# One raw-weight buffer fewer, an earlier GpSimd subtraction and later ScalarE weight copies, in an attention and two-MLP kernel

**Profile.** How to read it: one execution, slowest core, us unless ns; L and a number is a source line. 1 busy time by engine, 2 the same in 40 slices (tenths; PEclk the granted TensorE clock), 3 DMA queues, 4 the chain that set the end, 5 groups by cost and what they waited for, 6 DMA issues and landing times.

```text
span 1440.9 us, 22757 instructions
## 1 busy us (share of the span) xinstructions
PE 1285.6 (89%) x7944; PEld 1046.2 (73%) x7944; DVE 1153.5 (80%) x2332; ACT 773.8 (54%) x1480; POOL 338.0 (23%) x296
## 2 busy tenths in 40 slices
PE   5777778698998799789999989989999999999999
PEld 3444444576676677677877768877888999989898
DVE  8999998789999998999898999854675454555544
ACT  4676763566676455565664666633354444444432
POOL 3433420112122241122151231320113020121210
PEclk7898989999999899999999999999999999999999
DMA  7899991455657655756664665541354343333342
GB/s 254 308 333 340 321 333 58 149 205 191 208 177 240 214 199 173 258 202 231 237 229 143 234 220 202 197 152 60 114 170 147 125 143 128 120 126 120 117 154 81
DMA packets 113939, 274.34 MB, mean 190 GB/s; under 512 B 29345, under 2 KB 29346, under 8 KB 113826
## 3 DMA queue, kind: packets, MB, share of 16 engines
q1 hardware_dynamic: 102066, 225.68, 46.3%
q10 hardware_dynamic: 10368, 42.47, 7.8%
q0 software_dynamic: 1392, 4.73, 1.0%
HBM read 229.58 MB, written 42.73 MB: 189 GB/s over the span
## 4 chain that ended last, share of the span: by engine, by line
PE 48%; DVE 41%; issue 5%; DMA 2%; ACT 2%; POOL 1%; SPq 0%; ACTq 0%; DVEq 0%
PE Big L696 19%; DVE top L1043 17%; DVE wk L1055 16%; PE Big L679 11%; PE Sp L679 7%; DVE ex L1062 4%; PE Sp L723 2%; DMA wf<-in_weights 2%; PE Tp L627 2%; PE Tp L650 1%; PE Sp L735 1%; PE Tp L644 1%; DVE nmx L1050 1%; PE Tp L754 1%; DVE st L1141 1%
## 5 line engine op out<-in xcount | busy, mean ns | idle before, releaser
L696 PE MATMUL Big<-wr,hh 128*128 128x512 f32 x1152 | 366.0, 399 | 0.0
L679 PE MATMUL Big<-uh,wr 128*128 128x256 f32 (+1 forms) x1336 | 308.2, 321 | 18.4 <-ACT hh L911 16.5
L1043 DVE MAX8 top<-wk 128x8 f32<-128x576 f32 x432 | 304.6, 746 | 0.0
L679 PEld LDWEIGHTS Big<-uh,wr 128*128 128x128 f32 x1336 | 228.0, 194 | 38.2 <-issue 30.0
L696 PEld LDWEIGHTS Big<-wr,hh 128*128 128x128 f32 x1152 | 220.4, 191 | 42.5
L696 PE MATMUL Big<-wr,hl 128*128 128x512 f32 x576 | 240.3, 417 | 4.6 <-DVE wr L1194 4.4
L1055 DVE MATCH_REPLACE8 wk<-top,wk 128x576 f32<-128x576 f32 x288 | 211.6, 742 | 0.0
L679 PE MATMUL Big<-ul,wr 128*128 128x256 f32 (+1 forms) x668 | 209.0, 313 | 0.0
L463 POOL TENSOR_TENSOR hl<-hf,hh 128x256 fp32r<-128x256 f32 (+1 forms) x111 | 93.3, 841 | 491.9 <-ACT hh L911 491.9
L627 PE MATMUL Tp<-ident,ex 128*128 128x128 f32 x720 | 119.8, 296 | 75.8 <-DVE ex L1062 65.0
L627 PEld LDWEIGHTS Tp<-ident,ex 128*128 128x128 f32 x720 | 88.6, 150 | 119.9 <-issue 81.9
(11 more groups left out here) (134 smaller groups left out, 1875.7 us busy)
## 6 DMA issues: line engine op xcount, KB each, us to landing
wf<-in_weights SPq DMA_DIRECT2D x200, 512.0 KB, 4.1
wr<-w_low SPq DMA_DIRECT2D x222, 256.0 KB, 4.2
sc<-in_weights SPq DMA_DIRECT2D x56, 512.0 KB, 3.3
sc<-sc_ahead ACTq DMA_DIRECT2D x36, 576.0 KB, 5.4
w_low<-wr SPq DMA_DIRECT2D x32, 512.0 KB, 6.5
sc_ahead<-U ACTq DMA_DIRECT2D x18, 576.0 KB, 5.1
sc_ahead<-un ACTq DMA_DIRECT2D x9, 576.0 KB, 4.2
sc_ahead<-yb ACTq DMA_DIRECT2D x9, 576.0 KB, 6.2
```

The costliest lines, as they stand in the source:

```text
L679: last = nc.tensor.matmul(hidden(n), a[:, kd * P:(kd + 1) * P], x[:, kd, 0:P * SIZE[p]], start=(kd == 0 and j == 0), stop=(kd == KD - 1 an ...
L696: last = nc.tensor.matmul(Ac[:, j, :], a[:, n % 2, j * P:(j + 1) * P], w, start=(f == 0 and m == 0), stop=(f == KF - 1 and m == 2))
L1043: nc.vector.max(top[:, s % RING, r, :], src).then_inc(s_top, 1)
```

**Old kernel.**

| | us |
|---|---|
| median of 3 runs | 1442.71 (1439.76 to 1443.55) |
| profiled execution, its own time | 1442.71 |
| its span in the trace | 1440.9 |
| PE busy | 1285.6 (89%) |
| VectorE (DVE) busy | 1153.5 (80%) |
| ScalarE (ACT) busy | 773.8 (54%) |
| GpSimd (POOL) busy | 338.0 (23%) |
| chain that ended last | PE 48%, DVE 41%, issue 5%, DMA 2%, ACT 2%, POOL 1% |

**Computes.**

```python
scores = scale * np.matmul(q, k.transpose(0, 1, 3, 2))
kth = np.partition(scores, -32, axis=-1)[..., -32:-31]
scores = np.where(scores >= kth, scores, -1000000000.0)
attn = softmax(scores); x = heads_to_rows(attn @ v)       # (4, 576, 512)
u = x + np.real(np.fft.fft(np.fft.fft(x, axis=1), axis=2))
x = u + np.maximum(norm(u) @ w_ch1, 0.0) @ w_ch2           # first MLP, 512 -> 2048 -> 512
x = x + np.maximum((norm(x) * g_ln) @ w_ch1b, 0.0) @ w_ch2b  # second MLP
```

**Patch.**

- `wf` has two raw buffers in place of three; the loads, their semaphore counts and the waits that free a buffer follow from that.
- GpSimd's subtraction for an even tile `j` waits until the mask of pair `j/2` is done (`s_masked`), and no longer until the `nmx` of the next pair is done (`s_negmax`).
- Outside the first seven-unit slot, ScalarE's `highs(n)` (the weight copies `high_2(n + 1)` and `high_1(n + 2)`) move from before `y_out`, the second Fourier piece and `x_back` to the end of the slot.

```diff
-WFS = 3
-        wf = sb("wf", [P, WFS, 2, DM])
+        wf = sb("wf", [P, 2, 2, DM])
...
-            return n % WFS if n < UP else (n - UP) % RAWS
+            return n % 2 if n < UP else (n - UP) % RAWS
...
-            for j in range(WFS):
+            for j in range(2):
                 sp.dma_start(wf[:, j, :, :], w_raw[j]).then_inc(s_wraw[j], 16)
...
                 sp.wait_ge(s_wlow, j + 1)
-                if j + WFS < 2 * KF:
-                    sp.dma_start(wf[:, j % WFS, :, :], w_raw[j + WFS]).then_inc(s_wraw[j % WFS], 16)
+                if j + 2 < 2 * KF:
+                    sp.dma_start(wf[:, j % 2, :, :], w_raw[j + 2]).then_inc(s_wraw[j % 2], 16)
...
-                if n >= WFS:
-                    sp.wait_ge(s_w2h, n - WFS + 1)
+                if n >= 2:
+                    sp.wait_ge(s_w2h, n - 1)
...
             def weights_low(j):
                 if j % 2 == 0:
-                    pool.wait_ge(s_negmax, j // 2 + 2)
+                    pool.wait_ge(s_masked, j + 2)
                 pool.wait_ge(s_whigh, j + 1)
                 r = j % WRING
-                pool.tensor_tensor(wr[:, r, :, 1, :], wf[:, j % WFS, :, :], wr[:, r, :, 0, :].bitcast(f32),
+                pool.tensor_tensor(wr[:, r, :, 1, :], wf[:, j % 2, :, :], wr[:, r, :, 0, :].bitcast(f32),
                                    ALU.subtract).then_inc(s_wlow, 1)
...
                 if s < TILES:
                     x_out(s)
-                if s != START[0]:
-                    for n in units_at(s):
-                        highs(n)
                 for n in closing_at(s):
...
                 for n in units_at(s):
+                    if s != START[0]:
+                        highs(n)
                     if UP <= n + 2 < NUNITS:
                         w1_high(n + 2)
```

More of the change, by code:

```diff
@@ L316, in raw_buffer @@
         def raw_buffer(n):
-            return n % WFS if n < UP else (n - UP) % RAWS
+            return n % 2 if n < UP else (n - UP) % RAWS
         def raw(n):
             r = raw_buffer(n)
-            if r < 2 or n < UP:
+            if r < 2:
                 return wf[:, r, :, :]
@@ L328, in raw_times @@
         def raw_times(n):
-            split = sum(j % WFS == raw_buffer(n) for j in range(2 * KF))
-            return 16 * (split + sum(raw_buffer(m) == raw_buffer(n) for m in range(n + 1)))
+            first = KF if raw_buffer(n) < 2 else 0
+            return 16 * (first + sum(raw_buffer(m) == raw_buffer(n) for m in range(n + 1)))
         def pairs_before(b, i):
@@ L938, in weights_high @@
             def weights_high(j):
-                act.wait_ge(s_wraw[j % WFS], 16 * (j // WFS + 1))
+                act.wait_ge(s_wraw[j % 2], 16 * (j // 2 + 1))
                 if j >= WRING:
                     act.wait_ge(s_wst[j % WRING], 16 * (j // WRING))
-                nc.scalar.activation(wr[:, j % WRING, :, 0, :], wf[:, j % WFS, :, :], ACT.Copy).then_inc(s_whigh, 1)
+                nc.scalar.activation(wr[:, j % WRING, :, 0, :], wf[:, j % 2, :, :], ACT.Copy).then_inc(s_whigh, 1)
             def w1_high(n):
```

**Estimate beforehand.** The prediction took VectorE as the bound between 25 and 200 us, with no slack later to absorb a late start. It summed 1442.7 + 17 - 4 to about 1456 us, range 1448 to 1463.

**After the run.** Change in run time: +1.5%.

The changed kernel takes 1461.63 us, the median of 4 runs (1460.74 to 1468.54), against 1441.24 us (1439.38 to 1443.55) of the kernel before. The ratio is 1.0154, with a 95% interval of 1.0124 to 1.0186. The profiled execution took 1469.69 us, span 1467.9, so its trace shows some 6 us more than the usual difference. Of all executions behind the medians of this document one, 3028.67 us, fell in a slower state; it is of the kernel with the copies moved alone, whose ratio is taken without it, and whose median without it is 1442.35 in place of 1442.48.

What follows compares the result with a forecast made beforehand.

Steps and rivals of the forecast that it cites:

- the main cause: In the 25 to 200 us stretch, GpSimd's earlier subtractions hold VectorE's `nmx`, +17 us, all on the path.
- the second part: ScalarE's weight copies move behind the store of x, releasing it earlier: 3 to 5 us given back.
- First step: Between 25 and 200 us VectorE, busy 174.49 of 175 us, sets the pace; later stages have no slack for lateness.
- Second step: GpSimd's earlier subtraction holds `nmx` from 110.85 to about 112.0, some 1.1 us, in each of 16 pairs: +17 us.
- 0.24 us behind the mask: GpSimd's start-up after the mask ends at 109.47; its first subtraction would run from about 109.7 to 112.05.
- `nmx` is too small to be held: Rival: `nmx` doesn't need what GpSimd holds, nothing collides, earlier store of x gives 6 us: 1437; faster 0.09.
- Third step: Copies behind the store of x may give back 3 to 5 us; the lost third buffer costs 0 to 2.
- the copy is later too: With the third buffer lost, loads start one copy later, but the copy is later too: 0 to 2 us.

**Why the prediction had the main cause right and the second part with the wrong sign.**

**The main cause.** The change makes the kernel 20 us slower (1441.24 to 1461.63, ratio 1.0154), and two thirds of it come from one line: GpSimd's subtraction now starts when a pair's mask ends, so VectorE's next small `nmx` (the negated row maximum, once for each pair of tiles) is issued while GpSimd is still busy and takes 1.09 to 1.10 us in place of 0.17. With that wait changed alone the kernel took 1456.11 us against 1442.73. That the overlap does it, and not GpSimd's earlier start in itself, is shown by the run that kept the early start and issued `nmx` 1.33 us later, after GpSimd's end: 1438.59 us against 1442.22, with `nmx` back at 0.16. (Some 2 us of that are a gain of its own, 0.13 us in each of 16 pairs.)

**First step: VectorE sets the pace up to 200 us, and what it loses stays.** Right, nearly in full. With the wait changed alone the last `nmx` of that stage started 14.88 us late; at the last of the 72 pairs it was 12.16 us, and by the medians 13.4 us arrived at the end.

**Second step: `nmx` is held to about 1.1 us in each of 16 pairs, +17 us.** Right in mechanism, a little high in size. `nmx` did take 1.09 us, but the forecast booked the whole of it and not its growth: it took 0.17 before, so it grew by 0.93 us, and 16 times 0.93 is 15. The forecast also let GpSimd start 0.24 us behind the mask. That lag had been counted from the start of `nmx`; from its end (110.85 + 0.17 = 111.02) it was 0.07, and behind the mask it is 0.08. The Trainium skill, in "SBUF — State Buffer", section "Who interferes with whom", says that VectorE and GpSimd share one pair of SBUF ports, that a `tensor_scalar` able to use both reads takes it, that an instruction with at most one SBUF input outside such modes does not, and that whoever comes second waits for the whole instruction of the other. The traces agree: `nmx`, two elements wide, ended 0.03 us behind GpSimd's instruction, and MAX8 beside it kept 1.41 us for two. The forecast took the price from a mask instruction and left open whether `nmx` is too small to be held. The trace of before could have settled that: nine later `nmx` took 0.25 to 1.14 us, this one beside two GpSimd additions that began at 442.15 and took 2.52 us together.

```profile
442.30 1.14 DVE L1050 TENSOR_SCALAR nmx<-top 128x2 f32<-128x2 f32 x1
```

**Third step: moving ScalarE's copies behind the store of x gives back 3 to 5 us, and the lost buffer costs 0 to 2, entered in the sum as -4.** This is the step that failed: together the two parts cost 4 to 5 us. (The sum entered the gain alone; the 0 to 2 us are not in it.) The forecast priced the two parts one by one and added them. One by one the prices are near nothing: the move alone took 1442.48 us and the two buffers alone 1443.92, against 1442.73. Together, with GpSimd's old wait, they took 1447.92 (ratio 1.0007 to 1.0054).

The link is `high_2`, ScalarE's second copy of a weight tile, which frees its raw buffer. With three buffers the load of a raw tile does not wait for the latest `high_2`. With two it does, and the move puts that `high_2` at the end of the slot, so the load goes out only then: from 300 to 940 us 65 of 100 loads were held for that copy, against 3 of 99 before, 7 with the move alone and 11 with two buffers alone. One of them was issued at 591.99, behind a copy that began at 591.35. `high_1`, the first copy, finds it missing in the next slot, and behind `high_1` now stand the copy to pT (the transposed probabilities) and the exponentials, which TensorE and VectorE need: TensorE idled 3.79 us and VectorE 4.08, and the next pair's `nmx` fell 3.75 us further behind. TensorE's waits for pT went from 9.6 to 28.0 us between 240 and 940 us. With `high_2` alone put back in its old place, two buffers and a late `high_1` kept, and GpSimd's old wait, the kernel took 1439.67 us against 1442.22, and those waits were 10.1. The forecast's "the copy is later too" was true of the copy that uses the load and overlooked the copy that lets it go.

**Why the wait that did shrink paid nothing.** With the copies moved and three buffers, ScalarE's wait for loads fell from 55.1 to 30.1 us and that of the weight loads for x from 14.1 to 6.5, with no gain in time (ratio 0.9998). These waits were hidden, as the forecast half said: VectorE is busy 651 of the 700 us there, and TensorE's wait for its masked tiles grew from 32.1 to 39.0 us. To count 3 to 5 us of them was too much.

**The sum.** By the medians the wait brings 13.4 us and the other two parts together 5.2, in all 18.6; against the 1442.73 us of the 25 later executions of the kernel before, the changed kernel's 1461.63 is 18.9 more. Against its own 1441.24 it is 20.4, and by the ratio 22, with an interval of 18 to 27. So there may be no remainder, and the cause of a true one is open. The profiled execution, slower than the median of its kernel by 8 us, lost 11.3 us between the 18th and the last pair; the trace with both parts and GpSimd's old wait lost 7.0. That the forecast of 1456 us is what the wait alone measured (1456.11) is chance: its own price for the wait alone was 17 us, about 1460, and the -4 that never came brought it down. The measured median of 1461.63 is 5.6 above it, and the ratio applied to the first median of before (1442.71) gives 1464.9, just over the stated range.

**Not the clock, as far as it shows.** The granted TensorE clock was 0.957 in the trace before and 0.907 after, which invites an explanation. But from the last pair to the end, where TensorE is busy 97% of the time, the clock was 1.00 and 0.95 and the time 519.5 and 520.2 us. In the first stage VectorE sets the pace, and two MAX8 take 1.41 us in both traces. Between 240 and 940 us the clock was 0.96 before and 0.91 after; with both parts and GpSimd's old wait it was 0.97, and the 7.0 us were lost all the same. Whether it added to the rest of the 11.3 us is not shown.

**What to carry to other kernels.**

Where GpSimd works beside a saturated VectorE, place its instructions by VectorE's program: look which of VectorE's instructions falls inside, not how much free time GpSimd has, since a two-element one cost a microsecond here. When a ring loses a buffer, find the instruction that releases a slot and look where it stands in its engine's order; price that together with every move of it, not part by part. A load that comes late costs what stands behind its consumer in program order.

**What the runs showed of the hardware.**

`nmx` of 128x2 elements, 0.17 us when free, took 1.08 to 1.15 us in all 16 pairs of the changed kernel in which it was issued inside a GpSimd `tensor_tensor` of some 2.36 us, and GpSimd's instruction was no longer for it (the 32 subtractions took 2.34 to 2.38 us, and 2.36 to 2.38 before). Once `nmx` is out of its way, the earlier GpSimd start shows no cost (1438.59 against 1442.22, ratio 0.9963 to 1.0006). One 512 KB load lands in 4.3 us in the median of the changed kernel, but the one issued at 591.99 let its consumer start only at 599.13, 7.1 us later; a median tells little of a load that the path waits for.
